# Softmax by tile or pair from a small buffer, with weight parts and output sums on VectorE

### What is the reference?

```python
w = weight_gen - np.max(weight_gen, axis=-1, keepdims=True)
w = np.exp(w)
w = w / (np.sum(w, axis=-1, keepdims=True) + 1e-09)      # softmax over the 7 taps
x_pad = np.concatenate([np.zeros((B, pad, D)), x], axis=1)
x_unf = x_pad[:, idx, :].reshape(B, S, K, H, group)
a = np.einsum('bshk,bskhg->bshg', w, x_unf).reshape(B * S, D)
gate = 1.0 / (1.0 + np.exp(-(a @ w_gate)))
out = (gate * (a @ w_val)) @ w_out
```

### What does the change do?

- `weight_gen` is held in a buffer of one pair (`gen`), loaded pair by pair; the softmax writes into a second one (`expo`). Steps are numbered `r`: 0 and 1 are the two tiles of pair 0, and `r = pair + 1` is a later pair. The maximum, the subtraction and the exponential of pair + 1 run inside each pair.
- VectorE takes over from GpSimd: the subtraction of the maximum, the low parts of `w_gate` and `w_val` (in six parts) and of `w_out` (in two), and the sum of `y`'s halves. GpSimd keeps only the identity matrix.
- The first pair has an order of its own: `w1` group 1 is loaded and cast before `w2`, the transposes come one chunk later (`TURN_FIRST`), and the weights' low parts stand between the convolution steps.

```diff
-    BATCHES = [(0, 1), (1, 2), (2, 9), (9, PAIRS)]
     TURN = FC - 3
-    MAX_AT = 3
-    EXP_AT = {FC + 2: 2, 2 * FC - 2: 3}
+    TURN_FIRST = FC - 2
+    EXP_AT = 7
+    EXP_AT_FIRST = FC
+    ADD_AT = 3
+    W2_SPLIT = FC // 2
...
-        gen = sb("gen", [P, SPAN, H, K], F32)
+        gen = sb("gen", [P, 2 * TI, H, K], F32)
+        expo = sb("expo", [P, 2 * TI, H, K], F32)
...
+            def load_gen(pair):
+                sp.wait_ge(less_top, pair + 1)
+                sp.dma_start(gen[:].rearrange("p s h k -> p (s h k)"),
+                             g_rows[:, bass.ds(2 * TI * H * K * pair, 2 * TI * H * K)]).then_inc(gen_loaded, 16)
...
-            with nc.Fori(0, PAIRS - 1, engines=[sp.engine], hint_back_edge=True) as pair:
...
+            with nc.Fori(0, PAIRS - 2, engines=[sp.engine], hint_back_edge=True) as pair:
+                load_x(pair, 0)
+                load_gen(pair + 2)
+                load_x(pair, 1)
                 for i in range(2):
                     store(pair, i)
...
-            pool.wait_ge(less_top, 1)
-            less(1)
-            w1_parts_lo(0)
...
-            for pair in range(2, PAIRS):
-                less(pair)
...
-            add_y(PAIRS - 1, 0)
...
+            def exp(r):
+                act.wait_ge(less_top, r + 1)
+                act.activation(expo[:, tokens(r)], expo[:, tokens(r)], ACT.Exp).then_inc(exp_done, 1)
...
             w1_parts_hi(0)
+            w1_parts_hi(1)
             act.wait_ge(w2_loaded, 16)
             act.copy(w2_parts[:, :, 0], w2_raw[:]).then_inc(w2_hi_done, 1)
-            w1_parts_hi(1)
-            w1_parts_hi(2)
...
                 hidden_hi(s, s)
+                if s == 0:
+                    w1_parts_hi(2)
...
-                    if first and k in EXP_AT:
-                        exp(EXP_AT[k])
+                    if k == (EXP_AT_FIRST if first else EXP_AT) and not last:
+                        exp(pair + 2)
...
+            def less(r):
+                dve.wait_ge(top_done, r + 1)
+                wait(dve, smax_step, SMAX * r if not isinstance(r, int) or r > 1 else 0)
+                dve.tensor_tensor(expo[:, tokens(r)], gen[:, tokens(r)], over_taps(top[:, tokens(r)], r),
+                                  ALU.subtract).then_inc(less_top, 1)
...
+            def w1_parts_lo(q):
+                cols = slice(2 * q * P, (2 * q + 2) * P)
+                dve.wait_ge(w1_hi_done, 1 + [low <= 2 * q < past for low, past in GROUPS].index(True))
+                dve.tensor_tensor(w1_lo[:, :, :, cols], w1_raw[:, :, :, cols], w1_hi[:, :, :, cols].bitcast(F32),
+                                  ALU.subtract).then_inc(w1_lo_done, 1)
+            def w2_parts_lo(q):
+                chunks = slice(q * W2_SPLIT, (q + 1) * W2_SPLIT)
...
+            def add_y(pair, i):
+                dve.wait_ge(y_copied, 4 * pair + 2 * (i + 1))
+                wait(dve, stored[i], 16 * pair)
+                dve.tensor_tensor(y[i][:], y_parts[:, :, 0], y_parts[:, :, 1], ALU.add).then_inc(y_done, 1)
...
             for n in range(CONV):
                 conv(0, 0, n)
+            w1_parts_lo(0)
             for half in range(2):
                 a_parts_lo(0, 0, half)
+            w1_parts_lo(1)
+            w2_parts_lo(0)
+
+            FIRST_FILL = [("w1", 1, 2), ("w1", 3, 3), ("w1", 5, 4), ("w2", 6, 1), ("w1", 8, 5)]
             def fill(pair, i, j, last):
                 first = isinstance(pair, int) and pair == 0
-                per = [2, 2, 2, 1, 1, 1, 1, 2, 2]
+                if first:
+                    if i == 0:
+                        for what, at, q in FIRST_FILL:
+                            if at == j:
+                                yield what, q
+                        per = [0, 1, 2, 1, 2, 1, 1, 2, 1, 3]
+                    else:
+                        per = [0, 0, 1, 1, 2, 2, 2, 2, 2, 2]
+                else:
+                    per = [2, 2, 2, 1, 1, 1, 1, 2, 2]
...
+                if j == ADD_AT and not (first and i == 0):
+                    yield "add", i
+                if i == 0 and not last:
+                    if j == (FC - 2 if first else ADD_AT + 1):
+                        yield "maximum", 0
+                    if j == (FC - 1 if first else ADD_AT + 2):
+                        yield "less", 0
+                    if not first and j >= FC - SMAX:
+                        yield "softmax", j - (FC - SMAX)
...
-                    if ahead % FC in (TURN, TURN + 1) and ahead < 2 * FC:
+                        if first and ahead < FC and ahead % 2 == 0:
+                            pe.wait_ge(w1_lo_done, ahead // 2 + 1)
...
+                    if ahead % FC in (at, at + 1) and ahead < 2 * FC:
...
-                        pe.wait_ge(w2_lo_done, 1)
+                    if first and k % W2_SPLIT == 0 and k < FC:
+                        pe.wait_ge(w2_lo_done, k // W2_SPLIT + 1)
```

More of the change, by code:

```diff
@@ L75, in dynamic_conv_glu_kernel @@
         w2_parts = sb("w2_parts", [P, FC, 2, D], F32R)
-        top = sb("top", [P, SPAN, H], F32)
+        top = sb("top", [P, 2 * TI, H], F32)
         total = sb("total", [P, 2 * TI, H], F32)
@@ L113, in dynamic_conv_glu_kernel @@
         gen_first = [sem(f"gen_first{i}") for i in range(2)]
-        gen_rest = [sem(f"gen_rest{i}") for i in range(2)]
+        gen_loaded = sem("gen_loaded")
         w1_loaded = [sem(f"w1_loaded{i}") for i in range(len(GROUPS))]
@@ L155, in turn_bank, with turn_at, tokens, over_taps @@
             return up_ps[2] if isinstance(pair, int) and (pair, i, half) == (0, 0, 1) else turn_ps
[L157 to L163, removed]
+        def turn_at(pair):
+            return TURN_FIRST if isinstance(pair, int) and pair == 0 else TURN
+        def tokens(r):
+            return slice(r * TI, (r + 1) * TI) if isinstance(r, int) and r < 2 else slice(0, 2 * TI)
+        def over_taps(v, r):
+            n = tokens(r).stop - tokens(r).start
+            return v.unsqueeze(3).to_broadcast([P, n, H, K])
         STEPS = [("x", 0, 0), ("x", 1, 0), ("x", 2, 0)]
@@ L223, in load_w1, with first_gen @@
                                      w[P:D, cols]).then_inc(w1_loaded[c], 16)
-            def load_gen(batch, signal):
-                span = tokens(*BATCHES[batch])
+            def first_gen(t):
+                span = tokens(t)
                 sp.dma_start(gen[:, span].rearrange("p s h k -> p (s h k)"),
-                             g_rows[:, span.start * H * K:span.stop * H * K]).then_inc(signal, 16)
-            load_gen(0, gen_first[0])
+                             g_rows[:, span.start * H * K:span.stop * H * K]).then_inc(gen_first[t], 16)
+            def load_gen(pair):
+                sp.wait_ge(less_top, pair + 1)
+                sp.dma_start(gen[:].rearrange("p s h k -> p (s h k)"),
+                             g_rows[:, bass.ds(2 * TI * H * K * pair, 2 * TI * H * K)]).then_inc(gen_loaded, 16)
+            first_gen(0)
             first_x(0)
-            load_gen(1, gen_first[1])
+            first_gen(1)
             load_w1(0)
+            load_w1(1)
             sp.dma_start(w2_raw[:], w_out.rearrange("(c p) d -> p c d", p=P)).then_inc(w2_loaded, 16)
-            load_w1(1)
             load_w1(2)
@@ L238, in _, with load_x @@
             load_w1(3)
-            load_gen(2, gen_rest[0])
-            load_gen(3, gen_rest[1])
+            load_gen(1)
+            def load_x(pair, i):
+                sp.wait_ge(conv_step, CONV * (2 * pair + i + 1))
+                sp.dma_start(x_in[i][:], x_rows[:, bass.ds((2 * pair + 2 + i) * TI * D - PAD * D, (PAD + TI) * D)])\
+                    .then_inc(x_loaded[i], 16)
             def store(pair, i):
@@ L245, in store @@
                              y[i][:].rearrange("p i d -> p (i d)")).then_inc(stored[i], 16)
-            with nc.Fori(0, PAIRS - 1, engines=[sp.engine], hint_back_edge=True) as pair:
[L248 to L252, removed]
+            with nc.Fori(0, PAIRS - 2, engines=[sp.engine], hint_back_edge=True) as pair:
+                load_x(pair, 0)
+                load_gen(pair + 2)
+                load_x(pair, 1)
                 for i in range(2):
                     store(pair, i)
+            for i in range(2):
+                load_x(PAIRS - 2, i)
+            for i in range(2):
+                store(PAIRS - 2, i)
             store(PAIRS - 1, 0)
@@ L362, in _ @@
                 hidden_hi(s, s)
+                if s == 0:
+                    w1_parts_hi(2)
             def tiles(pair, last):
                 first = isinstance(pair, int) and pair == 0
+                turn = turn_at(pair)
                 for k in range(2, 2 * FC + 2):
@@ L380, in tiles @@
                         copy_y(pair, k // FC - 1, 1)
-                    if first and k == 2:
+                    if first and k == 4:
                         w1_parts_hi(3)
-                    if k % FC in (TURN, TURN + 1):
+                    if k % FC in (turn, turn + 1):
                         if k < FC:
```

(108 more changed lines are left out.)

### Where does the old version spend its time?

One profiled execution on the slowest core, in us unless ns is written; L12 is line 12 of the kernel. 1 busy time (PEld: TensorE's weight loads), 2 busy tenths in 40 slices (PEclk: granted clock), 3 DMA queues, 4 the chain that ended last, 5 costly groups with the idle time before them and its releaser, 6 DMA issues.

```text
span 1400.7 us, 19728 instructions
## 1 busy us (share of the span) xinstructions
PE 1351.4 (96%) x7104; PEld 1178.7 (84%) x7104; DVE 1006.4 (72%) x1397; ACT 566.8 (40%) x943; POOL 114.8 (8%) x57
## 2 busy tenths in 40 slices
PE   0998999999999999999999999999999999999998
PEld 0777888888888888888888888888888888888887
DVE  8877776767777776776777777776776777777753
ACT  2354434443434443434443434443434443434443
POOL 5302000000000000000000000000000000000000
PEclk9999999999999999999999999999999999999999
DMA  9000101101011100101101011100101101010000
GB/s 284 29 29 12 69 12 39 39 2 65 11 39 39 39 32 7 67 11 39 39 6 61 11 40 38 39 37 3 67 11 39 39 11 57 11 43 36 12 12 12
DMA packets 14310, 52.21 MB, mean 37 GB/s; under 512 B 1632, under 2 KB 4828, under 8 KB 14040
## 3 DMA queue, kind: packets, MB, share of 16 engines
q1 hardware_dynamic: 14296, 52.02, 10.6%
HBM read 39.43 MB, written 12.58 MB: 37 GB/s over the span
## 4 chain that ended last, share of the span: by engine, by line
PE 93%; DVE 5%; issue 1%; ACT 1%; DMA 0%; SPq 0%; ACTq 0%; DVEq 0%
PE up_ps L568 62%; PE y_ps L580 20%; PE y_ps L583 9%; DVE tap_x L190 2%; PE turn_ps L545 1%; DVE acc L195 1%; DVE h_lo L455 1%; DVE top L397 0%; DVE hid L451 0%; PE turn_ps L548 0%; DMA gen<-in_weight_gen_dram 0%; ACT h_hi L333 0%; ACT gen L311 0%; ACT L311 0%; ACT sig L328 0%
## 5 line engine op out<-in xcount | busy, mean ns | idle before, releaser
L451 DVE TENSOR_TENSOR hid<-up_ps,sig 128x512 f32<-128x512 f32 x384 | 265.0, 690 | 306.6 <-PE up_ps L568 181.2
L580 PE MATMUL y_ps<-w_parts,h_hi 128*128 128x384 f32 x1536 | 462.8, 357 | 0.0
L333 ACT CAST h_hi<-hid 128x512 fp32r<-128x512 f32 x384 | 238.7, 622 | 495.9 <-DVE hid L451 495.9
L583 PE MATMUL y_ps<-w_parts,h_lo 128*128 128x192 f32 x1536 | 385.5, 251 | 0.0
L328 ACT ACTIVATE sig<-up_ps 128x512 f32<-128x512 f32 x384 | 229.7, 598 | 268.1 <-PE up_ps L568 268.0
L455 DVE TENSOR_TENSOR h_lo<-hid,h_hi 128x512 fp32r<-128x512 f32 x384 | 266.9, 695 | 72.8 <-ACT h_hi L333 70.0
L568 PE MATMUL up_ps<-a_hi,w_hi 128*128 128x512 f32 x768 | 311.3, 405 | 3.0 <-DVE hid L451 1.1
L583 PEld LDWEIGHTS y_ps<-w_parts,h_lo 128*128 128x128 f32 x1536 | 292.9, 191 | 13.6
L568 PE MATMUL up_ps<-a_rem,w_hi 128*128 128x512 f32 x768 | 304.0, 396 | 0.0
L568 PE MATMUL up_ps<-a_hi,w_lo 128*128 128x512 f32 x768 | 302.7, 394 | 0.0
L568 PE MATMUL up_ps<-a_lo,w_hi 128*128 128x512 f32 x768 | 302.0, 393 | 0.0
(11 more groups left out here) (37 smaller groups left out, 321.0 us busy)
## 6 DMA issues: line engine op xcount, KB each, us to landing
x_in<-in_x_dram SPq DMA_DIRECT2D x30, 960.0 KB
out_dram<-y SPq DMA_DIRECT2D x31, 384.0 KB, 2.4
gen<-in_weight_gen_dram SPq DMA_DIRECT2D x2, 1568.0 KB, 9.8
w_raw<-in_moe_w_out_dram SPq DMA_DIRECT2D x1, 1152.0 KB, 6.9
w_raw<-in_moe_w_gate_dram SPq DMA_DIRECT2D x6, 128.0 KB, 4.6
w_raw<-in_moe_w_val_dram SPq DMA_DIRECT2D x6, 128.0 KB, 4.6
x_in<-in_x_dram SPq DMA_DIRECT2D x1, 768.0 KB
x_in<-in_x_dram SPq DMA_DIRECT2D x4, 135.0 KB
```

The lines of the kernel that those rows point to most:

```text
L333: act.copy(h_hi[k % HB][:], hid[k % 2][:]).then_inc(h_hi_done, 1)
L451: dve.tensor_tensor(hid[k % 2][:], val_ps(k)[:], sig[k % 2][:], ALU.mult).then_inc(hid_done, 1)
L580: pe.matmul(y_ps[:, b, 0:2 * D], h_hi[k % HB][:, cols], w2_parts[:, j].rearrange("p a d -> p (a d)"), start=(j == 0), stop=False, skip_gro ...
L583: mm = pe.matmul(y_ps[:, b, 0:D], h_lo[k % HB][:, cols], w2_parts[:, j, 0], start=False, stop=(j == FC - 1), skip_group_check=True)
```

### How long did it take before?

| | |
|---|---|
| time, median of 3 runs | 1403.29 us (1401.94 to 1403.32) |
| the profiled execution | 1402.56 us, span 1400.7 us |
| PE busy | 1351.4 us (96%) |
| DVE (VectorE) busy | 1006.4 us (72%) |
| ACT (ScalarE) busy | 566.8 us (40%) |
| POOL (GpSimd) busy | 114.8 us (8%) |
| chain of waits that ended last | PE 93%, DVE 5%, issue 1%, ACT 1% |

### Did it help?

Faster: a run takes 1.6% less time than it did.

| | before | after |
|---|---|---|
| time, median | 1403.3 us (1401.94 to 1403.44) | 1381.38 us (1379.71 to 1382.01) |
| ratio | | 0.9844, 95% interval 0.9833 to 0.9856 |
| span of the profiled execution | 1400.7 us | 1379.0 us |
| start of the first up-projection | 39.06 us | 24.32 us |
| first to next pair's first product | 95.78 us | 88.79 us |

The change made the kernel 1.6% faster. The last three lines split the span at two events of TensorE that both traces have: the first product of pair 0 and that of pair 1. The 21.7 us of span are 14.7 us at the start and 7.0 us in the first pair; the other 15 pairs are the same to 0.03 us.

The account below looks back on a forecast made before the run. Once started, TensorE sets the time; what can be gained lies before that, where VectorE's first convolution crawls. Sum: 1403.3 less 14 us at the start and 4 us in the first pair gives 1385 us, range 1379 to 1393.

Parts of the forecast that it names:

- The start, 14 us saved: Before the first up-projection: with GpSimd's subtractions gone, the first product comes near 25 us instead of 39.06 us.
- fourteen operations of at most 0.96 us: VectorE's first convolution at unhindered speed: 13.4 us at most, about 12 us since two are smaller.
- half-size softmax steps worth 1 us: Before the first convolution: softmax on a half-size tile starts its operations some 1 us sooner.
- The first pair gives back 4 us of some 15 lost: First pair, 95.8 us against about 81 us at the steady rate: 4 us of 15 regained.
- The later transposes shorten the lead of `a_rem`: First pair: transposes one step later shorten the lead of `a_rem`, already waited for 1.06 us.
- Steady pairs cost nothing: Steady pairs: about 3 us more VectorE work fits into 22 us idle; the short exponential with two table loads costs nothing.
- The strongest way to not faster: Exponential, table loads and VectorE work make TensorE wait 1.5 us in each of 14 pairs: adds 21 us, giving 1406 us.

### Why was the prediction right?

The main cause of the gain: GpSimd no longer reads SBUF while VectorE computes the first convolution, on which the first matmul waits. The first product came at 24.32 us instead of 39.06 us, which is 14.7 of the 21.7 us by which the span shrank. Four things show it. With the low weight parts alone moved from GpSimd to VectorE, the old kernel's first product came at 25.00 us and its time was 1392.5 us instead of 1403.4 us, though its first pair took 3.5 us longer. With them put back on GpSimd in the new kernel, three subtractions of 8.8 us in all fell beside the convolution, the first product came at 31.01 us, and the time was 1390.8 us. With three GpSimd subtractions added that nothing waits for, the first product came at 35.75 us and the time was 1393.3 us. With memsets in their place, 12.4 us of them, VectorE's operations kept 0.95 us and the time was 1382.6 us in a single run.

How such a hold shows in a trace: the VectorE operation that starts at 17.67 us, just behind a GpSimd subtraction that runs from 17.55 to 22.66 us, ends at 23.47 us, 0.81 us after GpSimd. It waited for the whole instruction and then ran at about its usual length. The Trainium skill ("SBUF — State Buffer", the section on the two separate sides) states this as a rule: VectorE and GpSimd share one port pair, which is "an exclusive lock, not a bandwidth split", and a VectorE operation with two SBUF inputs competes only with a GpSimd operation that reads SBUF. The traces agree on both halves: 4.82 us instead of 0.96 us beside a subtraction, 0.95 us beside a memset. They agree on the kind of operand too: in the first pair of the old kernel `h_lo`, with two SBUF inputs, had a mean of 822 ns, and 688 ns in the new one, while `hid`, with one input in PSUM, had 683 and 690 ns.

Point by point:

- *The start, 14 us saved.* Right in cause and size: 14.7 us. It was worked out as fourteen operations of at most 0.96 us in place of the stretched ones, and half-size softmax steps worth 1 us. The convolution began 1.3 us sooner than in the old kernel, and 0.7 us sooner than in the run that moved the low parts alone and kept the old softmax.
- *The first pair gives back 4 us of some 15 lost.* Right in sign, too small: it took 88.79 us instead of 95.78 us, 7.0 us less. This is the term that was mis-sized. The 4 us had no sum behind them: the prediction set VectorE's new work and the shorter lead of `a_rem` against the maxima and the long exponential that leave, and did not name two other waits that would go. In the old kernel TensorE was idle for 7.4 us of that pair, 4.8 us of them in two waits for the end of the next tile's convolution. Behind the second its granted clock was 0.50, and twelve matmuls took 2.99 us that took 1.61 us at a clock of 1.00 behind the first. The new kernel has neither wait, its idle time is 3.6 us, and its clock stays at 1.00: that is 5.2 of the 7.0 us. The convolution ended late because VectorE was full, and in part it was full because GpSimd held it up there as well: `tap_x` and `h_lo` exceed their means in the new kernel by (1515 - 949) x 12 and (822 - 688) x 23 ns, 9.9 us in all. Of GpSimd's 23.1 us in that pair 4.6 us are a weight part and 1.9 us a sum of `y`; the rest are subtractions of the maximum. To charge VectorE for the low parts was right: with them alone moved, the old kernel's first pair took 99.31 us, 3.5 us more, so the gain in this pair needs the rest of the change. Two runs give the size of single parts on top of the new kernel: fourteen spare maxima on VectorE cost the first pair 3.0 us (a single run), and the low parts put back on GpSimd cost it 3.0 us (five of the eight fell there). The split of the rest, between the long exponentials on ScalarE, GpSimd's subtraction of the maximum and the later transposes, was not tried and stays open.
- *The later transposes shorten the lead of `a_rem`.* Right: the new kernel waits 1.79 us for it twice, the old one 1.06 us once. With pair 1's transposes moved one chunk earlier the second of these waits vanished, the first pair took 86.84 us, and the time was 1378.8 us: part of the gain was given back here. The first of the two waits was not tried.
- *Steady pairs cost nothing.* Right: from pair 1's first product to the end the traces have 1265.86 us before and 1265.89 us after. Of the added 3 us of VectorE work per pair, 1.8 us replace time in which `tap_x` was held up by GpSimd's sum of `y` (twelve operations with a mean of 1102 ns before and 949 ns after), and the rest lies in VectorE's idle time. The exponential with its two table loads of 1.28 us each passes under TensorE's work.
- *The strongest way to not faster*, 1.5 us of TensorE waiting in each of 14 pairs, did not happen: in the new kernel all that the matmuls waited for is 22.5 us at the start, 0.3 us just before the first product, and two waits of 1.79 us in the first pair.

### What carries over to other kernels?

When a VectorE operation shows several times the duration that the same shape has elsewhere in the trace, look at what GpSimd does at that moment: work moved to GpSimd "for free" is paid by VectorE where GpSimd reads SBUF and the VectorE operation has both its inputs there. An operation with one input in PSUM paid nothing here. The price does not show where VectorE has idle time (26.6 us of held-up `tap_x` in the later pairs of the old kernel moved the end by nothing) and shows at its full length where a chain waits for VectorE, as before the first matmul. Split the span at events that both traces have, such as the first matmul of each stage: here two differences, at the start and in the first pair, make up the whole gain.

### What did the runs show beside?

- GpSimd's writes leave VectorE alone: six memsets of 128x2304, 12.4 us, beside operations that stayed at 0.95 us.
- A change of ScalarE's activation table cost 1.28 us here and no more: in the new kernel a sigmoid ends at 71.14 us, the load starts at 71.16 us, and the exponential starts at 72.45 us.
- TensorE's first ten microseconds hold far fewer matmuls than later ones, in the old kernel 32 and in the new one 31 against 53 at the steady pace. Most of the loss is that a matmul of 512 columns starts every 0.43 us at first and every 0.23 us from 44.93 us on (old kernel). That is the pace of the stretch behind 123.37 us whose granted clock was 0.50, but the rows of the start give 1.00, so its reason is not shown. The change does not touch this loss of about 4 us, which lies within the 15 us that the prediction counted as lost in the first pair.
